# A chunked delta-rule scan ahead of two feed-forward layers: 20 groups prepared ahead of the scan, one per step in it, and all inversions but the first on GpSimd

**Trace summary.** One profiled execution on the slowest core, in us unless ns is written; L12 is line 12 of the kernel. 1 busy time (PEld: TensorE's weight loads), 2 busy tenths in 40 slices (PEclk: granted clock), 3 DMA queues, 4 the chain that ended last, 5 costly groups with the idle time before them and its releaser, 6 DMA issues.

```text
span 1100.6 us, 24169 instructions
## 1 busy us (share of the span) xinstructions
PE 1053.8 (96%) x9418; PEld 884.0 (80%) x9418; DVE 665.8 (60%) x1124; ACT 591.8 (54%) x1160; POOL 470.5 (43%) x739
## 2 busy tenths in 40 slices
PE   9688978998999999999999999999999999999998
PEld 6477867988978888888888888888888888888887
DVE  5974676334469888788878879754343433333332
ACT  3644443444579787877777778553333333333322
POOL 5284804784059878777877788300000000000000
PEclk9898888999999999999999999999999999999999
DMA  9968787576522010100101012140101001010000
GB/s 216 205 126 197 165 176 159 104 186 170 133 58 73 15 58 1 58 1 1 59 1 58 1 58 67 34 129 1 58 1 38 21 1 58 1 58 1 4 26 29
DMA packets 177810, 77.17 MB, mean 70 GB/s; under 512 B 139456, under 2 KB 165184, under 8 KB 176576
## 3 DMA queue, kind: packets, MB, share of 16 engines
q1 hardware_dynamic: 167712, 70.90, 26.0%
q10 hardware_dynamic: 9984, 4.72, 1.7%
HBM read 54.63 MB, written 20.71 MB: 68 GB/s over the span
## 4 chain that ended last, share of the span: by engine, by line
PE 79%; DVE 9%; POOL 4%; issue 3%; DMA 2%; ACT 2%; SPq 1%; ACTq 0%; DVEq 0%; POOLq 0%
PE ps L1183 11%; PE ps L1185 11%; PE ps L1184 11%; PE ps L1169 11%; PE ps L1170 11%; PE ps L1171 11%; PE ps L593 2%; PE ps L575 2%; PE ps L568 2%; PE ps L524 2%; DVE scan_x L899 2%; POOL shared L460 2%; POOL scan_x L453 2%; DVE shared L906 1%; PE ps L551 1%
## 5 line engine op out<-in xcount | busy, mean ns | idle before, releaser
L1169 PE MATMUL ps<-x_split,weights 128*128 128x512 f32 x576 | 224.9, 390 | 2.7 <-DVE g_lo L1330 2.2
L1183 PE MATMUL ps<-g_hi,weights 128*128 128x512 f32 x576 | 224.1, 389 | 0.1
L1170 PE MATMUL ps<-x_split,weights 128*128 128x512 f32 x576 | 224.2, 389 | 0.0
L1171 PE MATMUL ps<-x_split,weights 128*128 128x512 f32 x576 | 224.1, 389 | 0.0
L1184 PE MATMUL ps<-g_lo,weights 128*128 128x512 f32 x576 | 224.1, 389 | 0.0
L1185 PE MATMUL ps<-g_hi,weights 128*128 128x512 f32 x576 | 224.1, 389 | 0.0
L1340 DVE TENSOR_TENSOR common<-common 128x512 f32<-128x512 f32 x96 | 66.3, 691 | 135.4 <-ACT common L1242 133.8
L1248 ACT ACTIVATE g_hi<-common 128x512 fp32r<-128x512 f32 x96 | 60.7, 633 | 140.6 <-PE ps L1185 136.2
L1169 PEld LDWEIGHTS ps<-x_split,weights 128*128 128x128 f32 x576 | 108.1, 188 | 26.4 <-DVE g_lo L1330 3.3
L1411 POOL TENSOR_TENSOR common<-common,g_hi 128x512 f32<-128x512 f32 x96 | 124.4, 1295 | 9.1 <-DVE g_hi L1318 9.1
L1404 POOL TENSOR_TENSOR common<-common 128x512 f32<-128x512 f32 x96 | 124.5, 1297 | 8.1 <-POOL common L1397 0.2
(11 more groups left out here) (117 smaller groups left out, 1893.5 us busy)
## 6 DMA issues: line engine op xcount, KB each, us to landing
scan_late<-kq_in SPq DMA_DIRECT2D x10, 896.0 KB, 7.3
shared<-w_in SPq DMA_DIRECT2D x32, 192.0 KB, 2.6
shared<-w_out SPq DMA_DIRECT2D x32, 192.0 KB, 3.2
scan_late<-q_in SPq DMA_DIRECT2D x12, 448.0 KB, 4.6
x_first<-y_t ACTq DMA_DIRECT2D x48, 96.0 KB, 3.2
shared<-x_first SPq DMA_DIRECT2D x6, 768.0 KB, 5.8
x_second<-shared SPq DMA_DIRECT2D x6, 768.0 KB, 4.2
shared<-x_second SPq DMA_DIRECT2D x6, 768.0 KB, 5.8
```

The source lines that it names most:

```text
L1169: pe.matmul(bank(n), lo, x_hi[:, slot, k, :], start=(k == 0), stop=False)
L1170: pe.matmul(bank(n), hi, x_lo[:, slot, k, :], start=False, stop=False)
L1171: mm = pe.matmul(bank(n), hi, x_hi[:, slot, k, :], start=False, stop=(k == KT - 1))
L1183: pe.matmul(ps_y[m], lo, g_hi[:, d, :], start=(f == 0), stop=False)
```

**Timings so far.**

- time, median of 3: 1103.47 us (1097.82 to 1105.52)
- profiled execution: 1102.34 us, span 1100.6 us
- TensorE matmul busy: 1053.8 us (96%)
- VectorE busy: 665.8 us (60%)
- ScalarE busy: 591.8 us (54%)
- GpSimd busy: 470.5 us (43%)
- first / last step of the scan opens: about 50.4 us / 304.6 us

**Computes.**

```python
# q, k, v: (4, 8, 768, 48), beta: (4, 8, 768), all f32
k_n = k / (np.linalg.norm(k, axis=-1, keepdims=True) + 1e-06)
for t in range(S):                       # S = 768
    y[:, :, t] = np.einsum('bhd,bhde->bhe', q[:, :, t], state)
    v_old = np.einsum('bhde,bhd->bhe', state, kt)
    state = state + bt[:, :, :, None] * np.einsum('bhd,bhe->bhde', kt, vt - v_old)
# x = y as (3072, 384)
h = x @ w_in                             # (384, 2048)
P = a[0] + a[1]*h + a[2]*h*h + a[3]*h*h*h
Q = 1.0 + abs(b[0])*abs(h) + abs(b[1])*h*h
x = (P / (Q + 1e-06)) @ w_out            # (2048, 384)
h = x @ w_in2
out = (np.maximum(h, 0.0) ** 2) @ w_out2
```

**Patch.**

- `UPFRONT` goes from 16 to 20 groups; each of steps 1 to 28 prepares one group and no step two, and VectorE takes `n` of the first eight groups alone.
- ScalarE takes `n` of a group behind its copy of the cross product, in one piece instead of two halves around it.
- The norms (`squares`, `sums`, `roots`, `scales`) run at other steps. Those of quad 4 stand inside the first inversion.
- GpSimd inverts rounds 1 to 5, and no longer waits for `inverse_turned` ahead of round 1.
- The steps at which SyncE issues its stores and loads move with it.

```diff
@@ -48,11 +48,10 @@
     SB = CHUNKS - 1
 
     RING = 32
-    UPFRONT = 16
+    UPFRONT = 20
     FIRST = 8
-    TWICE = (2, 8)
     PLACES = ((0, 1), (2, 3), (4, 5, 6, 7))
-    LEAD = UPFRONT + TWICE[1] - TWICE[0]
+    LEAD = UPFRONT - 1
     LAST_MM = GROUPS + 2
 
     W_LOADS = {31: (0,), 32: (1,), 34: (2,), 35: (3,), 37: (4, 5), 39: (6, 7), 42: (8,), 43: (9,), 44: (10,), 45: (11,),
@@ -63,32 +62,25 @@
     LOADS = 16 * (SUB + 3)
     INV_OPS = 2 * BL - 2
     INV_RING = 3
-    INV_OUT = (None, 6, 13, 23, 28, 36)
-    DVE_ROUND, DVE_STEPS, DVE_OPS = 3, range(12, 22), 6
+    INV_OUT = (None, 6, 14, 22, 30, 37)
+    DVE_ROUND, DVE_STEPS, DVE_OPS = 0, range(0), 7
     POOL_ROUNDS = tuple(r for r in range(1, ROUNDS) if r != DVE_ROUND)
     V_BY_DVE = tuple(range(1, QUADS))
-    WARM_FIRST, WARM_SUMS, WARM_FROM, FIRST_OP = 12, 2, 34, 2
+    WARM_FIRST, WARM_SUMS, WARM_EARLY, WARM_FROM, FIRST_OP = 12, 2, 22, 36, 2
     NORM_CHUNKS = ((0, 1, 2, 3),) + tuple((h,) for h in range(4, QUADS))
     NORM = 7
-
-    def mid_group(n):
-
-        return UPFRONT + 2 * n - TWICE[0] - 1 if TWICE[0] <= n <= TWICE[1] else None
+    SUM_OP = 46
 
     def end_group(n):
 
-        if mid_group(n) is not None:
-            return mid_group(n) + 1
-        if n < TWICE[0]:
-            return UPFRONT + n - 1 if n > 0 else None
-        return n + LEAD if n < GROUPS - LEAD else None
+        return n + LEAD if 1 <= n < GROUPS - LEAD else None
 
     def products_of(n):
 
-        return tuple(g for g in (mid_group(n), end_group(n)) if g is not None)
-
-    DVE_N = tuple(range(FIRST)) + tuple(mid_group(n) for n in range(TWICE[0], TWICE[1] + 1))
-    ACT_N = tuple(g for g in range(GROUPS) if g not in DVE_N)
+        return (end_group(n),) if end_group(n) is not None else ()
+
+    DVE_N = tuple(range(FIRST))
+    ACT_N = tuple(range(FIRST, GROUPS))
 
     def dve_n(g):
@@ -100,7 +92,7 @@
 
     def step_of_quad(h):
 
-        return {4: 4, 5: 5, 6: 7}[h] if h <= 6 else 4 * h + 4 - LEAD
+        return 4 * h + 4 - LEAD
 
     with ExitStack() as ctx:
         def sem(name):
@@ -250,10 +242,10 @@
             return k_sq_aside if h in (1, 3) else k_sq
 
         def square_step(h):
-            return 2 * h - 9 if h < 8 else 4 * h - 24
+            return max(4 * h - LEAD - 3, 0)
 
         def scales_step(h):
-            return 0 if h == 4 else square_step(h) + 1
+            return square_step(h) + 1
 
         def norm_chunk(h):
             return next(i for i, c in enumerate(NORM_CHUNKS) if h in c)
@@ -373,38 +365,42 @@
             move_cross(1)
             load_q(0)
             load_k(4)
+            load_kq(4)
             store_n(2)
             store_n(3)
-            load_q(1)
             load_blocks(1)
-            load_kq(4)
-            load_v(1)
             load_k(5)
             load_kq(5)
+            load_q(1)
+            load_v(1)
             load_k(6)
+            store_n(4)
+            load_kq(6)
             load_k(7)
             load_v(2)
             for n in range(LAST_MM):
                 for h in range(2, QUADS):
                     if n == 4 * h - 3:
                         load_cross(h)
-                for h in range(6, QUADS):
-                    if n == {6: 4, 7: 5, 8: 7}.get(h, 4 * h - 26):
+                for h in range(7, QUADS):
+                    if n == 4 * h - LEAD - 4:
                         load_kq(h)
-                if n == INV_OUT[1] - 1:
-                    store_inverse(1)
                 for h in range(9, QUADS):
                     if n == 4 * h - 26:
                         load_k(h)
-                for h in range(4, QUADS):
+                for h in range(5, QUADS):
                     if n == step_of_quad(h):
                         store_n(h)
+                if n == step_of_quad(5):
+                    load_blocks(2)
+                if n == INV_OUT[1]:
+                    store_inverse(1)
                 for r in range(2, ROUNDS):
                     if n == INV_OUT[r]:
                         store_inverse(r)
                 if n == 4 * 2 - 2:
                     load_inverse(2)
-                for r in range(2, ROUNDS):
+                for r in range(3, ROUNDS):
                     if n == step_of_quad(2 * r + 1) + 1:
                         load_blocks(r)
                 for h in range(3, QUADS):
@@ -488,8 +484,6 @@
             write_lower(0)
             for r in range(1, ROUNDS):
                 write_lower(r)
-                if r == 1:
-                    pool.wait_ge(inverse_turned, 1)
                 if r in POOL_ROUNDS:
                     invert(r)
             ff.gpsimd(pool)
@@ -500,7 +494,7 @@
 
                 zeros = z_cross[:, :, :].rearrange("r p d -> r (p d)")
                 for _ in range(count):
-                    pe.matmul(banks[0][:, 0:width], zeros[:, 0:P], zeros[:, 0:width], start=True, stop=True)
+                    pe.matmul(banks[4][:, 0:width], zeros[:, 0:P], zeros[:, 0:width], start=True, stop=True)
 
             def products_ready(g):
@@ -634,11 +628,18 @@
             warm(WARM_FIRST)
             pe.wait_ge(sum_ready, 4)
             warm(WARM_SUMS)
-            for g in range(UPFRONT):
+            for g in range(2 * FIRST):
                 products_ready(g)
                 for p in range(PAIRS):
                     products(g, p)
-            pe.wait_ge(p_copied, FIRST + 1)
+            pe.wait_ge(p_copied, FIRST + 5)
+            for i in range(WARM_EARLY, WARM_FROM, 2):
+                pe.wait_ge(dve_inv_step, i)
+                warm(1, 5 * C)
+            for g in range(2 * FIRST, UPFRONT):
+                products_ready(g)
+                for p in range(PAIRS):
+                    products(g, p)
             for i in range(WARM_FROM, INV_OPS - FIRST_OP, 2):
                 pe.wait_ge(dve_inv_step, i)
                 warm(1, 5 * C)
@@ -709,7 +710,7 @@
                     act.wait_ge(n_first, g + 1)
                 act.activation(group(g)[:, :, D2:D2 + C], np_bank(g)[:, :, C:2 * C], ACT.Copy).then_inc(p_copied, 1)
 
-            def take_n(g, pairs=range(PAIRS)):
+            def take_n(g):
                 h = g // 4
                 act.wait_ge(np_done, g + 1)
                 act.wait_ge(scale_ready, norm_chunk(h) + 1)
@@ -718,12 +719,11 @@
                     act.wait_ge(cross_moved[h % 2], 32)
                 else:
                     act.wait_ge(n_stored[h % 2], STORES * (h // 2 - 1))
-                for p in pairs:
+                for p in range(PAIRS):
                     at = g * PAIRS + p
                     mm = act.activation(n_all[:, h % 2, g % 4 * PAIRS + p, :], np_bank(g)[:, p, 0:C], ACT.Copy,
                                         scale=key_beta[:, at:at + 1])
-                if PAIRS - 1 in pairs:
-                    mm.then_inc(n_ready, 1)
+                mm.then_inc(n_ready, 1)
 
             def take_z_first(n):
                 act.wait_ge(z_open, n + 1)
@@ -767,45 +767,46 @@
                 if g % 4 == 3:
                     for s in range(0, SUB, 2):
                         pack_blocks(g // 4, s)
-            for g in range(FIRST, UPFRONT):
+            for g in range(FIRST, 2 * FIRST):
                 take_n(g)
-            for g in range(FIRST, UPFRONT):
+            for g in range(FIRST, 2 * FIRST):
                 copy_products(g)
             squares(4)
             scale_first_v()
+            roots(norm_chunk(4))
+            for g in range(2 * FIRST, UPFRONT):
+                take_n(g)
+                copy_products(g)
             act.wait_ge(const_ready, CONSTS)
             act.wait_ge(inverse_turned, 1)
             for groups in PLACES[0:2]:
                 for s in range(2):
                     act.activation(*place(groups, s), ACT.Copy).then_inc(placed_by_act, 1)
-            roots(norm_chunk(4))
             for n in range(LAST_MM):
                 new = [g for g in products_of(n) if g in ACT_N]
                 if n < GROUPS:
                     take_z_first(n)
-                for g in new:
-                    take_n(g, range(2))
                 if n >= 2:
                     take_y(n - 2)
                     take_state(n - 2)
+                for h in range(5, QUADS):
+                    if n == scales_step(h):
+                        roots(norm_chunk(h))
                 if n in X_SPLITS:
                     ff.split_x_hi(act, X_SPLITS.index(n), 0)
                 if n < GROUPS:
                     take_cross(n)
                 for g in new:
-                    take_n(g, range(2, PAIRS))
+                    take_n(g)
                 if n == 0:
                     for s in range(2):
                         act.activation(*place(PLACES[2], s), ACT.Copy).then_inc(placed_by_act, 1)
                 if n >= 3 and n % 2 == 1:
                     store_y((n - 3) // 2)
                 for h in range(5, QUADS):
-                    at = square_step(h)
-                    if n == at:
+                    if n == square_step(h):
```

(49 more changed lines are left out.)

**Estimate beforehand.** The serial supply of inverse blocks bounds the scan: round two near 94, three further rounds at 43.3, fifth at 224, ending near 262, step 40 near 271. Change within 1 us of zero: 1102 us, 1091 to 1110 in 8 of 10.

**After the run.** Slower: a run takes 2.5% more time than it did.

The changed kernel took 1131.78 us in the median of 4 runs (1127.59 to 1131.87), the kernel before 1104.49 us (1097.82 to 1106.86): ratio 1.0248, interval 1.0197 to 1.0299. It is slower beyond the noise; whether by more than 2% is just not settled. The profiled execution spans 1130.0 us against 1100.6.

What follows compares the result with a forecast made beforehand.

Steps and rivals of the forecast that it cites:

- Steps without a wait get shorter, towards 4.4 to 4.8 us: In the scan, removing double preparation, VectorE's inversion and ScalarE's early scaling should bring single steps from 5.5 us towards 4.4 to 4.8.
- The inverses' supply sets the end, and TensorE's gains turn into waits at steps 16, 24, 32 and 40: In the scan, serial rounds of inverse blocks, about 5.4 us a step, turn PE's savings into waits at these four steps.
- A round takes 43.3 us: On GpSimd, five serial rounds: inversion of 36.8 to 38.1 us, 5.3 from load issue to first product, 0.4 for store issue.
- Round 2 opens near 94 us: On GpSimd, group 23 made in step 4 and blocks loaded nearer 88 start round two near 94 instead of 100.00.
- The start is 3 us later: Ahead of the scan, eight scale operations and a sum inside the first inversion open the scan about 3 us later.
- Less contention for GpSimd, worth 1 us: Less contention with VectorE was put at 1 us on the good side of a sum within 1 us of zero.
- The rival named: GpSimd, freed of VectorE's inversion, at 35 us a round from 89: step 40 near 257, 1090 us; over 1% faster 0.2.

**Why the prediction was wrong.**

The main cause: the change shortens the lead of the products over the scan from 22 groups to 19, so the blocks of rounds 3, 4 and 5 reach GpSimd three steps nearer to the steps that need their inverses, and TensorE waits at steps 24, 32 and 40. The kernel before with round 3 on GpSimd took 1099.6 us with a lead of 22 and 1122.5 us with a lead of 19; the changed kernel, 1131.8 us, took 1105.4 us with its lead put back to 22. With the lead put back, the intervals into the steps that open rounds 3, 4 and 5 were 24.5 us shorter in sum.

A second, smaller cause is not the lead: the kernel has SyncE issue its transfers in one order, and inverses that are ready stand behind block stores in it. The change moved the store of round 1's inverses behind the stores and the load of round 2's blocks, and that of round 2's from step 13 to 14. Those of round 1 were ready at 87.3 us and stored at 98.60, those of round 2 ready at 138.7 and stored at 148.36; step 8 waited 8.89 us and step 16 7.42. With the lead of 22 put back the interval into step 16 was 13.27 us, no shorter than without that edit (13.26): round 2's inverses, ready at 125.1, were stored only at 149.10. With the inverses stored by GpSimd itself the changed kernel took 1120.8 us, 11.0 less, and the interval into step 8 fell from 15.00 us to 6.65. The gains of the two edits (26.4 and 11.0 us) do not add: each was taken alone, and together they exceed what the change cost.

Point by point, what was forecast (1102 us, 1091 to 1110) and what came:

- **Steps without a wait get shorter, towards 4.4 to 4.8 us: right in direction, too far in size.** Double preparation left steps 2 to 8. The intervals up to step 40 other than the first of the five rounds fell from 5.5 to 5.1 us in the mean and gained 14.8 us in all.
- **The inverses' supply sets the end, and TensorE's gains turn into waits at steps 16, 24, 32 and 40: right in kind.** The trace after has these waits (7.42, 3.90, 7.49 and 8.67 us) and one of 8.89 us at step 8 as well, which was not forecast, and neither was one of 3.56 us at step 20. The six were 39.9 us in all, where the kernel before had one of 2.0 us.
- **A round takes 43.3 us, because GpSimd's rounds follow each other with only a load between: this is the step that failed.** From the opening of one round on GpSimd to that of the next, the trace shows 55.5 us (101.48 to 156.93), 49.7 us (to 206.66) and 44.6 us (to 251.21). The sum took the end of the last inversion as what releases the next load. In truth the blocks were not in DRAM yet: round 2's inversion ended at 138.7, while the blocks of round 3 were being stored from 139.43 to 147.79, were loaded at 151.14 and opened the round at 156.93. GpSimd idled 18.3 us ahead of round 3 and 11.9 us ahead of round 4. Round 4 was the same: round 3's inversion ended at 194.8, while round 4's blocks were being stored from 190.75 to 201.32, to be loaded at 202.79. Only round 5 followed as the forecast had it, 44.6 us behind round 4, its load issued at 244.53, right behind the end of round 4's inversion at 244.1. So round 5's first product, forecast at 224, came at 252.7; of these 29 us the rounds' distance is 20 and the late opening of round 2 is 9. The inversions themselves were not too slow: rounds 2, 3 and 4 took 35.7, 36.4 and 35.9 us. The forecast should have dated the last group's product of each round (step 8r - 12 with the lead of 19) and walked from there: product, store, load, inversion, store, load, against the step 8r.
- **Round 2 opens near 94 us: 9 us too early.** Its first product ran at 102.95. The step that makes group 23 is one earlier than before, but the scan opened later, and SyncE issued the cross load, a 896 KB key load and the block stores ahead of the load (from 83.67 on; the load stands at 98.21).
- **The start is 3 us later: 6.5 us.** The first product of step 0 ran at 56.9 us instead of 50.4. The scale operations inside the first inversion moved its turn from 47.12 to 50.73, 3.6 us, as forecast. The other 3 us were not: VectorE's and ScalarE's copies into the diagonal were over by 55.3, but TensorE was still in 32 warm-up matmuls (47.95 to 56.94), queued behind the products of groups 16 to 19, which had run from 44.31. In the traces of the changed kernel as it is, with the inverses stored by GpSimd and with the lead of 22, those products opened at 44.31, 42.59 and 40.95 and the scan 12.56 us later each time (56.87, 55.15 and 53.51). No run took the warm-up out, so that it costs those microseconds is read from the traces, not tried.
- **Less contention for GpSimd, worth 1 us: right for round 2, wrong for round 5, and no help to the time.** Round 2's inversion took 35.7 us against 36.8 before. Round 5's took 39.2 us (252.7 to 291.9) against 38.1: six of its operations took 1.1 to 1.3 us beside a scaling of `v` or a weight split on VectorE, where five did before.
- **The rival named was "faster", with GpSimd at 35 us a round from 89 us on: the wrong side.** Its numbers also give 255 us for step 40 and not 257 (89, three times 40.7, 35 and 9.3). The strongest way to slower, blocks arriving late, was not priced at all, though the trace of before had the rows for it: GpSimd idled 11.6 us ahead of round 2 for blocks, and the 40.1 us of idle time ahead of round 4 showed that blocks, not GpSimd's time, set its start.

What did not cause it by itself: five inversions on GpSimd. Moving round 3 there in the kernel before, and nothing else, took 1099.6 us against 1103.3 (ratio 0.996). Whether they add something at a lead of 19 is open, as no run had that lead with round 3 on VectorE; that GpSimd sat idle for 18.3 and 11.9 us ahead of rounds 3 and 4 speaks against it there, while round 5's load did stand behind round 4's inversion. The Trainium skill, page "DMA: Bandwidth & Descriptors", section "Issuing engines are not separate DMA queues", says that issuing from several engines saves only the issuing sequencer's time, and that this is usually small. Here it was not small, with the waits and issues that stand in front counted in: the store of round 2's inverses was issued at 148.36 by SyncE, 9.7 us after they were ready at 138.7, and 0.3 us after they were ready by GpSimd.

Behind each wait the granted clock was lower, too. Through the steps that followed the five waits (107.0 to 112.5, 158.7 to 164.0, 209.0 to 215.0, 252.8 to 258.5 and 298.5 to 305.0 us) the granted clock was 0.67, 0.70, 0.72, 0.60 and 0.50 of 2.4 GHz, as it was 0.67 before, through the step behind the wait of 2.02 us (270.5 to 275.7). In the last of these TensorE worked at 1.2 GHz throughout after 8.67 us idle, and the interval into step 40 was 15.95 us, 11.6 over the 4.34 us of an undisturbed step, for a wait of 8.67.

**What to carry to other kernels.**

When preparation runs ahead of a pipeline through memory and a slow helper, take the lead in steps and compare it with the whole round trip (make, store, load, helper, store, load), dated from the last piece made, before counting what a step saves. A helper that sits idle until a DMA lands is not what limits the chain at that point; what feeds it is. Here giving the helper a fifth round cost nothing at a lead of 22 (1099.6 us against 1103.3), while taking its lead away cost 22.9 us. The profile before had both signs: GpSimd idle for 40 us for want of blocks, and TensorE already waiting 2 us for the last inverse, so nothing to spare. Then look where a finished result stands in the issuing engine's order: 9.7 and 11.3 us passed between the end of rounds 2 and 1 and the store of their inverses.

**What the runs showed that was not expected.**

- A GpSimd operation could take twice its time beside VectorE operations on 768 columns that read two operands from SBUF. Both timelines of the changed kernel, GpSimd then VectorE:

```profile
278.16 1.21 POOL L456 TENSOR_TENSOR shared<-shared,scan_x 128x220 f32<-128x220 f32 x1
279.45 1.17 POOL L449 TENSOR_TENSOR scan_x<-shared 128x210 f32<-128x210 f32 x1
...
277.87 1.03 DVE L857 TENSOR_TENSOR scan_common<-scan_common 128x768 f32<-128x768 f32 x1
278.82 1.36 DVE L1290 TENSOR_TENSOR weights<-shared,weights 128x768 fp32r<-128x768 f32 x1
```

  In the kernel before the operation with 210 columns took 572 ns in the mean of eight, here 1.17 us, so about 0.6 us were lost that time. The Trainium skill, "GPSIMD Engine Reference", section "1. Specifications", lists contention on the SBUF interface with VectorE instructions that have two SBUF inputs; the trace agrees.
- SyncE's issue of the same six block stores took from 3.5 us (87.39 to 90.94 in the kernel before) to 10.6 us (190.75 to 201.32 after). The second stood ahead of the load of round 4's blocks (202.79); what it cost alone was not tried.
